# The mean square of x from the second block on: turned and summed on VectorE, its root spread by DMA

## What was changed

For block 1 and every later block the squares, already added over the two halves of features, are turned in 32x32 squares and summed on VectorE. Three copies bring the partial sums of the other partitions to the first 32, where a second sum, the scale by 1/256 and the seed and rounds of the inverse root act on 32x16 values. A last turn lays them out as 16 rows of 32. The queue of SP writes these as 2 KB to a row in DRAM, waits for that, and reads the row back on to all 128 partitions in the second half of the scratch tile, which the scaling of x then reads. The matmuls of the mean square and of the spread are gone for these blocks, as are the rounding steps on ScalarE and VectorE around them. Block 0 stays as it was. For block 1 the columns and the seed are worked out in tile 8, the rounds in tile 9, and x is scaled in tile 10 (9 before); for later blocks in tiles 4, 5 and 9. Blank lines of the diff are left out.

```diff
...
-        return isinstance(b, int) and b < 2
+        return isinstance(b, int) and b == 1
...
         ones = sb("ones", [P, P])
-        mean_r = sb("mean_r", [P, P], F32R)
         root = sb("root", [P, 2, BLOCK])
...
         out_sb = sb("out_sb", [P, BLOCK // SQ, C // QUARTERS])
+        parts = sb("parts", [P, QUARTERS, BLOCK // SQ])
+        roots = sb("roots", [P, 4, SQ])
         halves = sb("halves", [P, 2, 4])
...
         small = sb("small", [P, 64])
+        root_row = nc.dram_tensor("root_row", [BLOCK], F32).ap()
...
         sq = scratch
+        mean, root_y, root_t, root_turned = (roots[0:SQ, i, :] for i in range(4))
+        ROOT_STEPS = 9 + 3 * ROOT_ROUNDS
         late_root = y1[:, 1, :]
...
         x_made, x_squared, xg_done, squares_added = sem("x_made"), sem("x_squared"), sem("xg_done"), sem("squares_added")
-        mean_r_done, sq_hi_done, sq_lo_done = sem("mean_r_done"), sem("sq_hi_done"), sem("sq_lo_done")
-        ms_spread, ms_copied, root_step = sem("ms_spread"), sem("ms_copied"), sem("root_step")
+        roots_cleared, root_step = sem("roots_cleared"), sem("root_step")
+        root_saved, root_spread = sem("root_saved"), sem("root_spread")
         ms_made, ms_ready, rinv_done = sem("ms_made"), sem("ms_ready"), sem("rinv_done")
...
                     sp.dma_start(rows(out, b)[quarter], row_tile(out_sb, b, quarter)).then_inc(out_free, 16)
+            def spread_root(b):
+                w = width(b)
+                sp.wait_ge(root_step, b * ROOT_STEPS)
+                sp.dma_start(root_row[0:w].rearrange("(s i) -> s i", i=SQ), root_turned[0:w // SQ, :])\
+                  .then_inc(root_saved, 16)
+                sp.wait_ge(root_saved, b * 16)
+                sp.dma_start(sq[:, 1, 0:w], root_row[0:w].rearrange("(a n) -> a n", a=1).broadcast_to([P, w]))\
+                  .then_inc(root_spread, 16)
...
+            spread_root(1)
             with sp.Fori(0, FULL - 2) as b:
                 load_v(b + 2)
+                spread_root(b + 2)
                 store_out(b)
             load_v(FULL)
+            spread_root(FULL)
             store_out(FULL - 2)
...
             inverse_rms(0)
-            inverse_rms(1)
             for n, (w, g) in enumerate(SPLITS_2):
...
                 round_weight(w, g)
-            def squares_high(b, dst):
-                w = width(b)
-                act.wait_ge(squares_added, b + 1)
-                nc.scalar.activation(dst[0][:, 0, 0:w], sq[:, 0, 0:w], ACT.Copy).then_inc(sq_hi_done, 1)
-            def mean_copy(b):
-                w = width(b)
-                act.wait_ge(ms_spread, b - 1)
-                nc.scalar.activation(sq[:, 0, 0:w], ps[:, X[0], 0:w], ACT.Copy, bias=1e-6).then_inc(ms_copied, 1)
...
                     mid[3] = [(x_gain, b, c) for c in range(CC)]
-                if not narrow(b):
-                    mid[3] = [(squares_high, b, vt)]
-                    mid[5] = [(mean_copy, b)]
...
             nc.vector.memset(sum_sq[:, :, :], 0.0).then_inc(qk_summed, 1)
-            dve.wait_ge(const_ready, 4)
-            nc.vector.tensor_scalar(mean_r[:, :], ones[:, :], 1.0 / C, None, ALU.mult).then_inc(mean_r_done, 1)
+            nc.vector.memset(roots[:, :, :], 1.0).then_inc(roots_cleared, 1)
             for i, slot, t0, n in chunks:
...
                 dve.wait_ge(ms_made, b + 1)
-                bank = Y[0] if b == 0 else X[0]
-                nc.vector.tensor_scalar(ms[:, 0:w // P], ps[:, bank, 0:w // P], 1.0 / C, 1e-6,
+                nc.vector.tensor_scalar(ms[:, 0:w // P], ps[:, Y[0], 0:w // P], 1.0 / C, 1e-6,
                                         ALU.mult, ALU.add).then_inc(ms_ready, 1)
...
-            def squares_low(b, dst):
-                w = width(b)
-                dve.wait_ge(sq_hi_done, b - 1)
-                nc.vector.tensor_tensor(dst[1][:, 0, 0:w], sq[:, 0, 0:w], dst[0][:, 0, 0:w].bitcast(F32), ALU.subtract)\
-                  .then_inc(sq_lo_done, 1)
+            def root_count(b, step):
+                return (b - 1) * ROOT_STEPS + step
+            def turn_squares(b):
+                w = width(b)
+                dve.wait_ge(squares_added, b + 1)
+                nc.vector.transpose(sq[:, 1, 0:w].rearrange("p (s t) -> p s t", t=SQ),
+                                    sq[:, 0, 0:w].rearrange("p (s t) -> p s t", t=SQ)).then_inc(root_step, 1)
+                dve.wait_ge(root_step, root_count(b, 1))
+                nc.vector.reduce_sum(parts[:, 0, 0:w // SQ], sq[:, 1, 0:w].rearrange("p (s t) -> p s t", t=SQ), AX_X)\
+                  .then_inc(root_step, 1)
+            def mean_square_columns(b):
+                n = width(b) // SQ
+                dve.wait_ge(root_step, root_count(b, 2))
+                for quarter in range(1, QUARTERS):
+                    nc.vector.tensor_copy(parts[0:SQ, quarter, 0:n], parts[quarter * SQ:(quarter + 1) * SQ, 0, 0:n])\
+                      .then_inc(root_step, 1)
+                dve.wait_ge(root_step, root_count(b, 5))
+                nc.vector.reduce_sum(mean[:, 0:n], parts[0:SQ, :, 0:n].rearrange("p q s -> p s q"), AX_X)\
+                  .then_inc(root_step, 1)
+                dve.wait_ge(root_step, root_count(b, 6))
+                nc.vector.tensor_scalar(mean[:, 0:n], mean[:, 0:n], 1.0 / C, 1e-6, ALU.mult, ALU.add)\
+                  .then_inc(root_step, 1)
...
-                w = width(b)
-                dve.wait_ge(ms_copied, b - 1)
-                nc.vector.tensor_scalar(root[:, 0, 0:w].bitcast(I32), sq[:, 0, 0:w].bitcast(I32), -0.5, float(0x5f3759df),
+                n = width(b) // SQ
+                if isinstance(b, int) and b == 1:
+                    dve.wait_ge(roots_cleared, 1)
+                dve.wait_ge(root_step, root_count(b, 7))
+                nc.vector.tensor_scalar(root_y[:, 0:n].bitcast(I32), mean[:, 0:n].bitcast(I32), -0.5, float(0x5f3759df),
                                         ALU.mult, ALU.add).then_inc(root_step, 1)
...
-                w = width(b)
-                steps = (b - 2) * (1 + 3 * ROOT_ROUNDS) + 1 + 3 * n
-                y, t = root[:, 0, 0:w], root[:, 1, 0:w]
+                cols = width(b) // SQ
+                steps = root_count(b, 8 + 3 * n)
+                y, t = root_y[:, 0:cols], root_t[:, 0:cols]
                 dve.wait_ge(root_step, steps)
...
                 dve.wait_ge(root_step, steps + 1)
-                nc.vector.tensor_tensor(t, t, sq[:, 0, 0:w], ALU.mult).then_inc(root_step, 1)
+                nc.vector.tensor_tensor(t, t, mean[:, 0:cols], ALU.mult).then_inc(root_step, 1)
                 dve.wait_ge(root_step, steps + 2)
...
+            def turn_root(b):
+                dve.wait_ge(root_step, root_count(b, ROOT_STEPS - 1))
+                nc.vector.transpose(root_turned, root_y).then_inc(root_step, 1)
             def x_norm(b, c):
                 w = width(b)
-                if narrow(b):
-                    dve.wait_ge(rinv_spread, b + 1)
-                    by = ps[:, X[1], 0:w]
-                else:
-                    dve.wait_ge(root_step, (b - 1) * (1 + 3 * ROOT_ROUNDS))
-                    by = root[:, 0, 0:w]
+                dve.wait_ge(root_spread, b * 16)
+                by = sq[:, 1, 0:w]
                 dve.wait_ge(xg_done, (b - 1) * 2 + c + 1)
...
                 if narrow(b):
-                    work = {3: [(add_squares, b)], 5: [(mean_square, b)]}
+                    work = {3: [(add_squares, b), (turn_squares, b)], 8: [(mean_square_columns, b), (root_seed, b)]}
+                    work |= {9: [(root_better, b, n) for n in range(ROOT_ROUNDS)] + [(turn_root, b)]}
                 else:
...
                     work |= {0: [(turn_v, b, 0), (turn_v, b, 1), (vt_low, b, 0, vt), (vt_low, b, 1, vt)]}
-                    work |= {3: [(squares_low, b, vt)], 5: [(root_seed, b)]}
-                    work |= {6 + n: [(root_better, b, n)] for n in range(ROOT_ROUNDS)}
-                work[9] = [(x_norm, b, 0), (x_norm, b, 1)]
+                    work |= {3: [(turn_squares, b)], 4: [(mean_square_columns, b), (root_seed, b)]}
+                    work |= {5: [(root_better, b, n) for n in range(ROOT_ROUNDS)] + [(turn_root, b)]}
+                work[10 if narrow(b) else 9] = [(x_norm, b, 0), (x_norm, b, 1)]
                 for j in work:
...
                 pe.wait_ge(squares_added, b + 1)
-                if b:
-                    pe.wait_ge(xg_done, CC)
                 for n in range(BLOCK // P):
...
                 return mm
-            def spread_mean(b, squares):
-                w = width(b)
-                pe.wait_ge(mean_r_done, 1)
-                pe.wait_ge(xg_done, (b - 1) * 2 + 1)
-                pe.wait_ge(sq_hi_done, b - 1)
-                nc.tensor.matmul(ps[:, X[0], 0:w], mean_r[:, :], squares[0][:, 0, 0:w], start=True, stop=False)
-                pe.wait_ge(sq_lo_done, b - 1)
-                nc.tensor.matmul(ps[:, X[0], 0:w], mean_r[:, :], squares[1][:, 0, 0:w], start=False, stop=True)\
```

(7 more changed lines are left out.)

## The program it belongs to

```python
def _attn_ref(q, k, v, tau):                 # (1, 6016, 256)
    qn = q / (np.linalg.norm(q, axis=1, keepdims=True) + 1e-06)
    kn = k / (np.linalg.norm(k, axis=1, keepdims=True) + 1e-06)
    s = kn.transpose(0, 2, 1) @ qn / tau     # 256 x 256
    s = s - s.max(-1, keepdims=True)
    a = np.exp(s)
    a /= a.sum(-1, keepdims=True) + 1e-09
    return v @ a

def _moe_ref(x, w_gate, w_val, w_out, rms_g):   # 256 -> 1536 -> 256
    rms = np.sqrt(np.mean(x * x, axis=-1, keepdims=True) + 1e-06)
    xn = x / rms * rms_g
    g = xn @ w_gate
    silu = g * (1.0 / (1.0 + np.exp(-g)))
    return silu * (xn @ w_val) @ w_out

def _moe2_ref(x, w_gate, w_val, w_out):
    gate = 1.0 / (1.0 + np.exp(-(x @ w_gate)))
    return gate * (x @ w_val) @ w_out
```

## Where the time went without the edit

| | before |
|---|---|
| time, median of three | 1255.18 us |
| time of the profiled execution | 1254.44 us |
| its span | 1252.6 us |
| granted TensorE clock, mean | 0.999 |
| PE busy | 1241.6 us (99%), 5600 matmuls |
| VectorE (DVE) busy | 712.2 us (57%), 1070 instructions |
| ScalarE (ACT) busy | 466.4 us (37%) |
| GpSimd (POOL) busy | 30.9 us (2%) |
| chain that ended last, share of PE | 98% |

### Its profile

The page is one execution under the profiler, slowest core; times in us unless marked ns, Lnnn a source line. Parts: engine busy times, 40 slices in busy tenths (PEclk is TensorE's granted clock), DMA queues, the critical chain, the costliest instruction groups (busy, mean ns, idle before and its releaser), DMA issues.

```text
span 1252.6 us, 15468 instructions
## 1 busy us (share of the span) xinstructions
PE 1241.6 (99%) x5600; PEld 1043.4 (83%) x5600; DVE 712.2 (57%) x1070; ACT 466.4 (37%) x761; POOL 30.9 (2%) x25
## 2 busy tenths in 40 slices
PE   8999999999999999999999999999999999999998
PEld 7888888888888888888888888888888888889888
DVE  6787646556546555654655655655555565456343
ACT  5654543333333333333333333333333433333332
POOL 0001600000000000000000000000000000000000
PEclk9999999999999999999999999999999999999999
DMA  9930000100100100100010010010010001000000
GB/s 343 322 82 1 1 1 1 35 0 0 34 0 0 34 0 0 26 8 0 0 34 0 0 34 0 0 34 0 0 34 0 0 7 23 1 1 18 1 17 13
DMA packets 60569, 34.43 MB, mean 27 GB/s; under 512 B 50816, under 2 KB 54144, under 8 KB 60544
## 3 DMA queue, kind: packets, MB, share of 16 engines
q1 hardware_dynamic: 59744, 33.89, 9.5%
q10 hardware_dynamic: 800, 0.20, 0.1%
HBM read 27.92 MB, written 6.16 MB: 27 GB/s over the span
## 4 chain that ended last, share of the span: by engine, by line
PE 98%; DVE 0%; DMA 0%; ACT 0%; SPq 0%; issue 0%; DVEq 0%; ACTq 0%
PE ps L802 21%; PE ps L804 21%; PE ps L803 21%; PE ps L953 10%; PE ps L952 10%; PE ps L951 10%; PE ps L903 3%; DMA qk<-in_k 0%; PE ps L853 0%; PE ps L865 0%; PE ps L863 0%; SPq L270 0%; PE ps L846 0%; PE ps L886 0%; PE ps L834 0%
## 5 line engine op out<-in xcount | busy, mean ns | idle before, releaser
L735 DVE TENSOR_TENSOR h<-ps,h 128x512 f32<-128x512 f32 (+1 forms) x276 | 187.7, 680 | 238.5 <-PE ps L804 226.9
L467 ACT ACTIVATE h_hi<-h 128x512 fp32r<-128x512 f32 (+1 forms) x276 | 171.6, 622 | 354.1 <-DVE h L735 354.1
L462 ACT ACTIVATE h<-ps 128x512 f32<-128x512 f32 (+1 forms) x276 | 162.2, 588 | 332.7 <-PE ps L804 332.7
L740 DVE TENSOR_TENSOR h_lo<-h,h_hi 128x512 fp32r<-128x512 f32 (+1 forms) x276 | 188.5, 683 | 129.9 <-ACT h_hi L467 127.2
L953 PE MATMUL ps<-h_hi,w_lo_o 128*128 128x512 f32 (+1 forms) x576 | 221.5, 385 | 0.0
L951 PE MATMUL ps<-h_hi,w_hi_o 128*128 128x512 f32 (+1 forms) x576 | 221.5, 385 | 0.0
L952 PE MATMUL ps<-h_lo,w_hi_o 128*128 128x512 f32 (+1 forms) x576 | 221.5, 385 | 0.0
L731 DVE TENSOR_TENSOR h<-ps,h 128x512 f32<-128x512 f32 (+1 forms) x132 | 89.7, 679 | 137.4 <-ACT h L462 137.4
L951 PEld LDWEIGHTS ps<-h_hi,w_hi_o 128*128 128x128 f32 x576 | 108.1, 188 | 20.6
L952 PEld LDWEIGHTS ps<-h_lo,w_hi_o 128*128 128x128 f32 x576 | 108.1, 188 | 20.5
L953 PEld LDWEIGHTS ps<-h_hi,w_lo_o 128*128 128x128 f32 x576 | 108.1, 188 | 20.5
(11 more groups left out here) (140 smaller groups left out, 1393.2 us busy)
## 6 DMA issues: line engine op xcount, KB each, us to landing
v_in<-in_v SPq DMA_DIRECT2D x44, 128.0 KB, 3.0
out<-out_sb SPq DMA_DIRECT2D x44, 128.0 KB, 2.4
qk<-in_q SPq DMA_DIRECT2D x10, 512.0 KB, 8.1
qk<-in_k SPq DMA_DIRECT2D x10, 512.0 KB, 9.3
w_raw_g<-in_moe_w_gate SPq DMA_DIRECT2D x6, 512.0 KB, 8.0
w_raw_v<-in_moe_w_val SPq DMA_DIRECT2D x6, 512.0 KB, 8.9
w_raw_o<-in_moe_w_out SPq DMA_DIRECT2D x6, 512.0 KB, 9.5
qk<-in_q SPq DMA_DIRECT2D x3, 256.0 KB, 3.2
```

What stands on the lines that cost most here:

```text
L462: nc.scalar.activation(h[:, slot, 0:w], ps[:, GATE[slot], 0:w], ACT.Sigmoid).then_inc(sig_done, 1)
L467: nc.scalar.activation(h_hi[:, part, 0:w], h[:, slot, 0:w], ACT.Copy).then_inc(hi_done, 1)
L735: nc.vector.tensor_tensor(h[:, slot, 0:w], ps[:, VALUE[slot], 0:w], h[:, slot, 0:w], ALU.mult).then_inc(h_done, 1)
L740: nc.vector.tensor_tensor(h_lo[:, part, 0:w], h[:, slot, 0:w], h_hi[:, part, 0:w].bitcast(F32), ALU.subtract).then_inc(lo_done, 1)
```

## Measured

About level: a run takes 0.27% less time than it did.

The changed kernel takes 1251.99 us, the median of 8 runs (1251.27 to 1253.03), against 1255.16 us before. The ratio is 0.9973, with a 95% interval of 0.9964 to 0.9981. That is 3.2 us saved, where 4.4 were forecast.

A forecast was written before the change was run, and what follows sets the result against it. TensorE was taken to bound the kernel from end to end, busy for 99% of the span. Savings of 4.5 and 1.8 us, together 6.3, less a 1.9 us wait left 4.4: 1250.8 us, between 1248.7 and 1253.0 8 times in 10.

The forecast's parts named there:

- 6.3 us of matmuls: On TensorE's queue: matmuls removed from the path in blocks 2 to 11 and for block 1 save 6.3 us together.
- one wait of 1.9 us: Before block 1: TensorE wants the first low part of x near 112.0, VectorE ends it near 113.9; 1.9 us lost once.
- Twenty mean matmuls: Blocks 2 to 11: two matmuls fewer each, 0.46 us per block, the last at three quarters, saving 4.5 us.
- Block 1's small matmuls: For block 1: two groups of eight small records, each holding TensorE's queue about 0.9 us, go away, saving 1.8 us.
- The new work on VectorE and the DMAs: From block 2 on: root ready in tile 5, wanted in tile 9 some 16 us later, so the DMAs are hidden.
- Block 1's two DMAs: After block 1's rounds, starting at 102.56: two dependent DMAs of 2 to 3 us each end about 109; VectorE waits behind.
- the new small operations off the path: Added small VectorE operations lie off the path, with VectorE idle about 2 us in a tile of 4.08 us.

## Review

### Why the prediction was right, and 1.2 us too hopeful

The forecast was a saving of 6.3 us of matmuls less one wait of 1.9 us, so 1250.8 us with a range of 1248.7 to 1253.0. The kernel measured 1251.99 us against 1255.16. The main cause is that TensorE, which sets the pace, has less to do: with the new way in blocks 2 to 11 alone the kernel took 1250.72 us on a chip where the kernel before took 1255.55, and from the start of block 1's layer to the last matmul it needed 1131.3 us where the kernel before needed 1135.8.

- **Twenty mean matmuls are worth 4.5 us, since matmuls follow each other without a gap: right.** With this part alone that stretch is 4.4 us shorter; in the changed kernel it is 4.3.
- **Block 1's small matmuls are worth 1.8 us: right.** It is seen whole only where nothing else ends last: with block 1's root made by GpSimd a tile earlier, block 0's first layer took 53.1 us (from its first matmul to block 1's) in place of 54.9.
- **The new work on VectorE and the DMAs are hidden in blocks 2 to 11: right.** The root was ready in tile 5, its spread 256 KB landed in 3.1 us (median), and x was scaled four tiles of 4.08 us later. One more 2 KB trip through DRAM for each block left this stretch at 1131.5 us.
- **Block 1's two DMAs end 6.4 us after the rounds of its root start, and VectorE waits in order behind them: right.** They ended 6.7 us after it (102.41 to 109.08).
- **That costs TensorE 1.9 us once: the term that was mis-sized; it cost 2.5.** Between its last matmul before the gap and the first one of block 1, 4.13 us passed in the changed kernel (109.70 to 113.83), where seven starts in a row take 1.59. The difference is 2.5 us. Most of the wait also fell on another operation than forecast: 1.5 us on the low part of tile 10's result (an input of block 0's output matmuls), which VectorE makes after the scaling, and 0.5 on x. The two don't add to each other's price: in either case TensorE could not begin block 1 before that low part of x was there.

Where the 0.6 us between 1.9 and 2.5 come from: the forecast worked its 1.9 out on the schedule of the kernel before, and both ends were off. First, it had TensorE want the first low part of x at about 112.0; but TensorE waits for that part ahead of its first matmul of block 1, which began at 111.81, and this is 0.2 us more. Second, it had VectorE start the rounds where the scaling had begun, as if VectorE too would move forward by the 1.8 us of saved matmuls. It reached the rounds only 1.5 us earlier (44.2 us after the first matmul of block 0's first layer, where it had reached the scaling at 45.7), and this is 0.3 us more. The forecast had put the new small operations off the path, with VectorE idle about 2 us in each tile of 4.08. In the kernel before it was idle, in block 0's first layer, 0.99, 1.06 and 1.28 us ahead of tiles 5, 8 and 9, and next to nothing ahead of tiles 6 and 7, where it also makes low parts of weights; 1.4 us of turn and sum in tile 3 and 1.25 us of columns and seed in tile 8 filled it up. The last 0.1 us is what is left of smaller differences: the DMAs took 0.2 to 0.3 more than forecast, VectorE's operations behind them 0.3 less, and 0.15 passed from the end of the low part (113.68) to the matmul. These shares are read from the rows and were not tried one by one.

So block 1's part of the change saved 1.8 us and gave back 2.5. (Matmuls after a gap also start late: 0.31 us passed from the first of block 1 to the next, not 0.23. That falls into the stretch behind, and fits its 4.3 us in place of 4.4.) With it alone the first layer grew from 54.9 to 55.7 us and the time did not fall (1256.41 against 1255.55 us, ratio 1.0003, 0.9994 to 1.0012). With its rounds one tile (4.08 us) earlier the kernel took 1249.93 us, where the changed one took 1252.2 on the same chip, and the first layer was 2.1 us shorter, which shows the wait for the DMAs as the main cause of what block 1 gave back.

By stretches the change saves 3.6 to 3.7 us, and the medians of two comparisons say 3.2 and 3.4. The 0.3 to 0.5 us between them lie within the interval of the ratio (2.4 to 4.5 us) and stay unexplained. So of the 1.2 us by which the forecast was too hopeful, 0.6 are the wait, 0.2 are a stretch that is 4.3 and not 4.5 us shorter, and some 0.4 have no cause shown. The head of the kernel, up to the first matmul of block 0's first layer, ended at 56.9 us in one trace of the kernel before and at 58.1 in another (57.3 to 60.6 in those of the changed kernel and its variants), so the 1.3 us that it differed by between the traces of the two profiled executions above (56.9 and 58.2) says nothing of the change.

### What to carry to other kernels

Where one engine holds the whole chain without a gap, what leaves its queue can be added up from start to start, and it held here within 0.1 us in 4.5. A small round trip through DRAM (4.7 us here from the write to the data on all partitions) is free where some tiles lie between its start and its use, and has to be checked for the first block by itself, where the schedule is tight. When the leading engine gets faster, check whether the next one was keeping up only because of the old pace: move its latency earlier first, and then take work from it.

### What the runs showed of the hardware

- TensorE's granted clock stayed at 1.00 (2.4 GHz) over the changed kernel's 1.92 us between two starts, and was at 0.50 (1.2 GHz) after 3.97 us between two starts with one more DMA in the chain. There six matmuls took 2.72 us (113.19 to 115.91) and not 1.36. The gap had grown by 2.05 us and the first layer by 2.5.
- A 2 KB write from 16 partitions to DRAM released the next DMA 1.36 us after its issue; the broadcast of that row to 128 partitions (256 KB) took 3.1 us (median). The Trainium skill's page "DMA: Bandwidth & Descriptors", in "Anatomy of one DMA", puts the fixed part of one DMA at about 2.0 us, measured for DMAs issued by GpSimd; the write here, issued by SP, was quicker than that.
- On VectorE a dependent operation on 32x16 values takes 0.16 us and follows the one before at 0.20, while one on 128x512 takes 0.69. A thirty-second of the columns (and a quarter of the partitions) is about four times cheaper.
- A power of 32x16 values on GpSimd took 2.89 us in its trace and one of 128x4 1.01 to 1.39 us. VectorE ran four operations beside the first, at their usual 0.68 to 0.69 us, two of them with both inputs in SBUF. Beside GpSimd's subtraction of 128x1024, one such operation took 2.56 us in place of 0.68. Whether the size or the kind of GpSimd's operation makes the difference was not tried.
